# The product of two weights in fp32 instead of three fp32r passes, and its loads in another order

### What does this kernel compute?

```python
# attention with decay, 4 x 8 heads, S = 576, D = 64
scores = scale * q @ k.T + cum[:, :, :, None] - cum[:, :, None, :]   # causal
attn = softmax(scores); x = attn @ v                                 # -> x [2304, 512]
# first feed-forward (w1, w2: 512x1024, w3: 1024x1024, w_out: 1024x512)
x = ((x @ w1) * (x @ w2) @ w3) @ w_out
# RMS norm, then the second (w_gate, w_val: 512x1536, w_out: 1536x512)
xn = x / rms(x) * rms_g
out = (silu(xn @ w_gate) * (xn @ w_val)) @ w_out
```

### Which lines change?

- w3 and w_out are no longer split. The w34 matmuls read them as they were loaded, in fp32: one matmul for each block in place of three fp32r ones (64 in place of 192), each over 512 columns.
- All eight blocks of w3 have a place of their own, so no load waits for a block to come free; they lie in the places of w12 tiles 2 to 5, and w_out in those of 6 and 7.
- In the queue the loads of the second pair (q, k, v) stand ahead of w3 blocks 2 and 3, g and w12 tiles 0 and 1. The wait for the saved cumulative sums moves to the load that reads them. w3 blocks 2 to 7 follow one per slot.
- The w12 splits stand in slots 21 to 29 instead of 6, 8, 20 and 22 to 27.

```diff
-    W12_SLOT = (6, 8, 20, 22, 24, 25, 26, 27)
+    W12_SLOT = (21, 22, 23, 24, 25, 26, 28, 29)
...
-        w3T, w3_raw = [], []
-        for i in range(4):
-            place_i = W_AT + (2 + i) * TILE_B if i < 2 else XS_PLACE + (i - 2) * TILE_B
-            w3T.append(at(f"w3T{i}", [P, 2, FT, P], F32R, place_i)[0])
-            w3_raw.append(at(f"w3_raw{i}", [P, FT * P], F32, place_i + HALF_B)[0])
-        wout, _ = at("wout", [P, FT, 2, DM], F32R, W_AT + 4 * TILE_B)
-        wout_raw, _ = at("wout_raw", [P, FT, 2, DM], F32, W_AT + 4 * TILE_B)
+        w3T = [at(f"w3T{i}", [P, FT, P], F32, W_AT + 2 * TILE_B + i * HALF_B)[0] for i in range(FT)]
+        wout, _ = at("wout", [P, FT, DM], F32, W_AT + 6 * TILE_B)
...
             def load_cum(h):
-                if h >= 2:
-                    sp.wait_ge(score_ps, free_after(h))
+                sp.wait_ge(cum_saved, 16)
+                sp.wait_ge(score_ps, free_after(h))
...
-            load_w3(2)
-            load_w3(3)
-            sp.dma_start(g_col[:, :], g).then_inc(g_in, 16)
-            for t in range(2):
-                load_w12(t)
-            sp.wait_ge(cum_saved, 16)
-
             for s in range(GROUPS):
                 p, grp = divmod(s, 5)
                 if grp == 0 and p >= 1:
@@
                     load_qk(2 * p + 2)
                     load_v(p + 1)
+                if s < FT - 2:
+                    load_w3(s + 2)
+                if s == 2:
+                    sp.dma_start(g_col[:, :], g).then_inc(g_in, 16)
+                if s in (4, 5):
+                    load_w12(s - 4)
...
-                for n in w34_ends(s):
-                    if n + 4 < FT:
-                        load_w3(n + 4)
-                if s in (17, 21):
-
-                    sp.wait_ge(w34_ps, FT if s == 21 else 6)
-                    for t in range(4, FT) if s == 21 else (2, 3):
+                if s in (12, 17, 21):
+
+                    sp.wait_ge(w34_ps, {12: 4, 17: 6, 21: FT}[s])
+                    for t in {12: (2, 3), 17: (4,), 21: (5, 6, 7)}[s]:
                         load_w12(t)
...
             def w34_piece(w):
                 n, quarter = divmod(w, 4)
                 if quarter == 0:
-                    pe.wait_ge(w3T_lo, n + 1)
+                    pe.wait_ge(w3_in[n], 16)
                     if n >= 2:
                         pe.wait_ge(w34_lo, n - 1)
                 for fb in range(2 * quarter, 2 * quarter + 2):
-                    if n == 0:
-                        pe.wait_ge(wout_lo, fb + 1)
-                    for x, (a, b) in enumerate(PASSES):
-                        mm = pe.matmul(ps[:, Y + n % 2, :], w3T[n % 4][:, a, fb, :], wout[:, fb, b, :],
-                                       start=(fb == 0 and x == 0), stop=(fb == FT - 1 and x == 2))
+                    if n == 0 and fb % 4 == 0:
+                        pe.wait_ge(wout_in[fb // 4], 16)
+                    mm = pe.matmul(ps[:, Y + n % 2, :], w3T[n][:, fb, :], wout[:, fb, :],
+                                   start=(fb == 0), stop=(fb == FT - 1))
...
-            def w3T_hi_part(n):      # ScalarE, 128x1024, eight of them; and its VectorE twin w3T_lo_part
-            def wout_hi_part(i):     # ScalarE, 128x512, eight of them; and its VectorE twin wout_lo_part
...
             def weights(s):
-                for i in range(2 * s, 2 * s + 2) if s < 4 else ():
-                    wout_hi_part(i)
-                if s in (0, 2, 4, 6):
-                    w3T_hi_part(s // 2)
                 for n in w34_ends(s - 1):
                     w34_hi_part(n)
-                for n in w34_ends(s - 2):
-                    if n + 4 < FT:
-                        w3T_hi_part(n + 4)
...
             def xs_hi(c):
                 act.wait_ge(x_ready, evacs_to(batches_for(c)))
-                if c == 0:
-                    act.wait_ge(w34_ps, FT)
```

More of the change, by code:

```diff
@@ L131, in fused_kernel @@
         LATE = place[0]
-        xs, XS_PLACE = at("xs", [P, 2, 2, KT, CB], F32R)
+        xs, _ = at("xs", [P, 2, 2, KT, CB], F32R)
         us, _ = at("us", [P, 2, 2, CB], F32R)
@@ L200, in fused_kernel @@
         wout_in = [sem(f"wout_in{i}") for i in range(2)]
-        wout_hi, wout_lo = sem("wout_hi"), sem("wout_lo")
-        w3_in = [sem(f"w3_in{i}") for i in range(4)]
-        w3T_hi, w3T_lo = sem("w3T_hi"), sem("w3T_lo")
+        w3_in = [sem(f"w3_in{i}") for i in range(FT)]
         w34_ps, w34_hi, w34_lo = sem("w34_ps"), sem("w34_hi"), sem("w34_lo")
@@ L268, in load_cum @@
             def load_cum(h):
-                if h >= 2:
-                    sp.wait_ge(score_ps, free_after(h))
+                sp.wait_ge(cum_saved, 16)
+                sp.wait_ge(score_ps, free_after(h))
                 sp.dma_start(kb[64:66, h % 2, :].bitcast(F32), cum_dram[h]).then_inc(cum_in[h % 2], 16)
             def load_w3(n):
-                if n >= 4:
-                    sp.wait_ge(w34_ps, n - 3)
-                sp.dma_start(w3_raw[n % 4][:, :], w3t[n]).then_inc(w3_in[n % 4], 16)
+                sp.dma_start(w3T[n][:, :, :].rearrange("p f n -> p (f n)"), w3t[n]).then_inc(w3_in[n], 16)
             def load_w12(t):
@@ L292, in _ @@
                                  cum_parts[h:h + 1, part, :].bitcast(F32)).then_inc(cum_in[h], 16)
-                sp.dma_start(wout_raw[:, 4 * h:4 * h + 4, LO, :],
+                sp.dma_start(wout[:, 4 * h:4 * h + 4, :],
                              w_out[h * DM:(h + 1) * DM, :].rearrange("(i p) n -> p i n", p=P)).then_inc(wout_in[h], 16)
@@ L674, in copy_o @@
                                    ps[64 - 64 * side:128 - 64 * side, O, c0:c0 + n], ACT.Copy).then_inc(o_copied, 1)
-            def w3T_hi_part(n):
-                act.wait_ge(w3_in[n % 4], 16 * (n // 4 + 1))
-                act.activation(w3T[n % 4][:, HI, :, :].rearrange("p f n -> p (f n)"), w3_raw[n % 4][:, :],
-                               ACT.Copy).then_inc(w3T_hi, 1)
-            def wout_hi_part(i):
-                act.wait_ge(wout_in[i // 4], 16)
-                act.activation(wout[:, i, HI, :], wout_raw[:, i, LO, :], ACT.Copy).then_inc(wout_hi, 1)
             def w34_hi_part(n):
@@ L910, in add_o @@
                         dve.tensor_tensor(x, ps[rows, O, P * side + 64:P * side + 128], x, ALU.add).then_inc(x_ready, 1)
[L912 to L920, removed]
             def w34_lo_part(n):
@@ L927, in weights @@
             def weights(s):
[L928 to L931, removed]
                 for n in w34_ends(s - 1):
                     w34_lo_part(n)
-                for n in w34_ends(s - 2):
-                    if n + 4 < FT:
-                        w3T_lo_part(n + 4)
             def w12_lo_part(t):
```

### What does the profiler show before the change?

One profiled execution on the slowest core, in us unless ns is written; L12 is line 12 of the kernel. 1 busy time (PEld: TensorE's weight loads), 2 busy tenths in 40 slices (PEclk: granted clock), 3 DMA queues, 4 the chain that ended last, 5 costly groups with the idle time before them and its releaser, 6 DMA issues.

```text
span 1036.7 us, 17305 instructions
## 1 busy us (share of the span) xinstructions
PE 992.9 (96%) x6506; PEld 939.9 (91%) x6506; DVE 494.2 (48%) x1220; ACT 426.6 (41%) x1025; POOL 242.5 (23%) x326
## 2 busy tenths in 40 slices
PE   3889979999999999999999999999999999999998
PEld 2767869999999999999999999999999999999997
DVE  7777767666666676653566653211211212212111
ACT  4565656556556565553434442211311312212111
POOL 5555544455444444515300000000000000000000
PEclk9899989999999999999999999999999999999999
DMA  7322321111111111003102310100100100100001
GB/s 280 126 88 82 136 110 62 45 44 62 62 63 62 63 62 53 11 2 92 31 2 82 112 51 1 31 1 1 31 0 0 30 0 0 30 0 8 22 0 31
DMA packets 23786, 51.05 MB, mean 49 GB/s; under 512 B 2092, under 2 KB 11308, under 8 KB 23720
## 3 DMA queue, kind: packets, MB, share of 16 engines
q1 hardware_dynamic: 23720, 50.19, 14.3%
HBM read 45.30 MB, written 4.87 MB: 48 GB/s over the span
## 4 chain that ended last, share of the span: by engine, by line
PE 84%; DVE 6%; ACT 5%; issue 3%; DMA 1%; POOL 0%; SPq 0%; DVEq 0%; ACTq 0%; POOLq 0%
PE ps L602 29%; PE ps L540 18%; PE ps L612 14%; PE ps L555 7%; PE ps L507 4%; PE ps L522 3%; PE ps L481 3%; PE ps L467 3%; PE ps L459 2%; ACT probs L653 2%; DVE probs L874 1%; DMA cum_log_decay<-cum_parts 1%; DVE xs L946 1%; DMA v_raw<-v_l 1%; ACT qa L646 1%
## 5 line engine op out<-in xcount | busy, mean ns | idle before, releaser
L602 PE MATMUL ps<-xc,wtile 128*128 128x384 f32 x1728 | 311.1, 336 | 0.0
L602 PEld LDWEIGHTS ps<-xc,wtile 128*128 128x128 f32 x1728 | 301.6, 188 | 5.1
L540 PE MATMUL ps<-xs,wtile 128*128 128x256 f32 x1728 | 229.8, 286 | 9.9 <-DVE prod L996 4.8
L540 PEld LDWEIGHTS ps<-xs,wtile 128*128 128x128 f32 x1728 | 215.0, 190 | 13.7 <-DVE prod L996 7.6
L1067 DVE TENSOR_TENSOR prod_c<-ps,prod_c 128x384 f32<-128x384 f32 x72 | 40.2, 558 | 293.2 <-PE ps L602 293.2
L612 PE MATMUL ps<-wod,uc 128*128 128x512 f32 x648 | 160.7, 393 | 0.0
L612 PEld LDWEIGHTS ps<-wod,uc 128*128 128x128 f32 x648 | 120.5, 188 | 23.6 <-DVE uc L1070 1.3
L653 ACT ACTIVATE probs<-probs,row_min 128x128 f32<-128x128 f32 (+2 forms) x144 | 83.8, 583 | 126.6 <-DVE row_min L874 126.6
L387 POOL TENSOR_SCALAR probs<-probs,row_inv 128x128 f32<-128x128 f32 (+2 forms) x144 | 81.3, 576 | 226.1 <-DVE row_inv L884 226.0
L555 PE MATMUL ps<-us,w 128*128 128x256 f32 x864 | 116.1, 283 | 1.3 <-DVE us L1000 1.2
L555 PEld LDWEIGHTS ps<-us,w 128*128 128x128 f32 x864 | 107.9, 189 | 2.9 <-DVE us L1000 1.9
(11 more groups left out here) (84 smaller groups left out, 1050.8 us busy)
## 6 DMA issues: line engine op xcount, KB each, us to landing
qk_raw<-qk SPq DMA_DIRECT2D x32, 608.0 KB, 3.9
w_raw<-w_gv SPq DMA_DIRECT2D x12, 512.0 KB, 3.4
v_raw<-v_l SPq DMA_DIRECT2D x16, 320.0 KB, 4.3
out<-act_T SPq DMA_DIRECT2D x18, 256.0 KB, 2.7
w_raw<-w3t SPq DMA_DIRECT2D x8, 512.0 KB, 5.6
w_raw<-w SPq DMA_DIRECT2D x8, 512.0 KB, 5.5
wo_raw<-wo SPq DMA_DIRECT2D x12, 256.0 KB, 2.6
wout_raw<-w_out SPq DMA_DIRECT2D x2, 1024.0 KB, 6.9
```

Of the source, the lines that this page charges most:

```text
L540: mm = pe.matmul(ps[:, up_bank(n), j * CB:(j + 1) * CB], up_w(t, a, j, kt), xs[:, c % 2, b, kt, :], start=(kt == 0 and x == 0), stop=(kt = ...
L602: mm = pe.matmul(ps[:, slot + j, 0:CC], up_w(t, a, j, kt), xc[:, b, kt, :], start=(kt == 0 and x == 0), stop=(kt == KT - 1 and x == 2))
```

### What were the times without the change?

| | |
|---|---|
| time, median of 3 | 1039.5 us (1038.64 to 1039.8) |
| profiled execution, its time / its span | 1038.62 / 1036.7 us |
| TensorE busy | 992.9 us, 96% |
| VectorE, ScalarE, GpSimd busy | 494.2, 426.6, 242.5 us |
| mean granted clock | 0.992 of full |
| w34 matmuls (L522) | 23.1 to 125.7 us |
| first stage B matmuls (L540) | 136.5 us |

### What was expected?

In slots 2 to 21 it took almost only TensorE to bind from about 70 us, and transfers and hi/lo splits before. Cost +8 and gain -11.5 gave about 3.5 us less: 1036 us, 8 in 10 between 1029 and 1045.

### Faster or slower?

Faster: a run takes 0.55% less time than it did.

The changed kernel takes 1034.4 us (median of five, 1033.1 to 1035.1) against 1039.5: a ratio of 0.9945, with a 95% interval of 0.9932 to 0.9959, or 5.1 us less. The profiled execution took 1033.08 us; its span is 1030.8 us, 5.9 less than before.

The account below looks back on a forecast made before the run.

Parts of the forecast that it names:

- The price of one product: w34 on TensorE: an fp32 product takes four clocks per column, 0.85 us for 512 columns, 55 us for 64 products.
- The share of the price that arrives: Slots 2 to 21: of about 11 us more TensorE work, slots before 70 us hide part; 7 to 9 reach the chain.
- The gain ahead of stage B: Slots 2 to 21: splits off the chain, a low clock avoided and earlier v together save 11 to 12 us.
- splits of 2.5, 1.3, 1 and 1 us: w3 splits on VectorE (2.5, 1.3) and ScalarE (about 1 each) leave the chain; with the w12 splits about 8 us.
- two w12 splits of 1.3: The two w12 splits on the chain, 1.3 us each, move behind; counted within the gain of about 8 us.
- a low clock of 1.5: A stretch of 12 matmuls took 4.3 instead of 2.8 us at a low clock after idling; some 1.5 us gained.
- The queue: The second pair's v lands at 29 us behind 2.5 MB of weights; going first saves perhaps 2 to 3 us.
- the step that what is won up to stage B arrives undiminished: Behind slots 2 to 21 TensorE is nearly full until the end, so gains or losses there reach the end whole.
- The strongest case against: TensorE already bounds nearly every slot: all 11 us arrive, only 4 to 6 return, 1045 us; no chance of its own.

### Why was the prediction right, and which of its terms were off?

The forecast was 1036 us, 3.5 less than before, from 8 us of cost and 11.5 of gain. The kernel takes 1034.4, 5.1 less. Direction and mechanism held; the sizes did not. In the profiled executions (5.9 us less) the cost is 11 us, the gain ahead of stage B 20, and behind the start of stage B (the first feed-forward) 3.5 us are lost that the forecast put at nothing. That the sum came within 2 us is in part luck: a gain short by some 9 us stands against a cost and a loss short by 3 and 3.5.

**The main cause.** The product w34 = w3 @ w_out in fp32 takes the splits of w3 and w_out off ScalarE and VectorE, and these splits had made TensorE wait in slots 2 to 21. It costs TensorE 11 us and gains more: alone, with the old queue order and the w12 splits in their old slots, it made the kernel 3.7 us faster (ratio 0.9964, 0.9952 to 0.9977). Everything but the fp32 product gained nothing (1041.7 us, ratio 1.0011). The change has two other parts. The queue order adds 5 to 7 us of gain (ratio 0.9893 against 0.9964 with the old w12 slots, 0.9945 against 0.9994 with the new), but only beside the fp32 product; part of that is clock, since the runs with the old order and the new slots spread from 1037.3 to 1041.5 us and only those at the lower mean clocks reached 1040. The moved w12 splits take about 5 us away (3 with the old queue order: ratio 0.9994 against 0.9964).

**The price of one product was right.** I took four clocks per column from the sum of squares and estimated 0.85 us for each of 64 products; it is 0.86 (two instructions of 0.43 us). By the Trainium skill ("FP8 and Floating Point Precision", TensorE Precision Notes), true fp32 takes "4 passes through PE array", and the trace agrees in sum: 4 x 512 columns in 0.86 us are 2.4 columns per ns, with the granted clock at its 2.4 GHz level.

**The share of the price that arrives was too low.** I let the slots before 70 us hide part of the 11 us, and counted 8. Nearly all of it arrives: with the price brought down to that of three fp32r passes by shorter matmuls, 10.8 us of instructions, stage B started 10.4 us earlier and the kernel took 1025.2 us (ratio 0.9857 against 0.9945). The slip was to judge the hiding by the engines' load of before, when the same change takes that load away. VectorE's share of the w34 stretch fell from 76% (77.5 of 102.6 us) to 63%, and not one wait of TensorE was left.

**The gain ahead of stage B was far too low.** I listed pieces of the chain (splits of 2.5, 1.3, 1 and 1 us, two w12 splits of 1.3, a low clock of 1.5, the queue 2 to 3) and came to 11 to 12 us (as listed they add up to 12 to 13). By the traces it is 20: stage B starts 9.4 us earlier although TensorE has 11 us more to do. Three pieces make it up. TensorE's first w34 matmul starts 3.3 us earlier (19.8 against 23.1 us): in slot 0 ScalarE had waited 1.7 us for w_out to land, to split it and a w3 block, and VectorE made 3.3 us of remainders after it, ahead of the minimum over the scores (`row_min`) for which TensorE then waited 4.3 us. Inside the w34 stretch its 10.8 us of idle time (102.6 less 91.8 us busy) all go. The remaining 6 us, an estimate, are TensorE's pace: it is busy only 4.5 us longer there (96.3 against 91.8) with 11 us more to do. Before, the granted clock was 0.55 from 35 to 40 us and 0.66 from 60 to 65 (0.95 over the stretch, 1.00 after the change), both times after TensorE had been idle; this is the term that I had put at 1.5 us. The longest waits read "for row_min": the splits stand in VectorE's order ahead of it, so the wait carries another instruction's name.

**The queue was priced too low, and by the wrong reason.** I had the second pair's v waiting behind 2.5 MB of weights, for 2 to 3 us. What held it longest was the queue's wait for the saved sums, 8.4 us from 13.1 to 21.5: v was asked for at 21.9 us and is now at 14.3. Its own transfer was not the gain, since it took 7.1 us before and takes 9.2 now; GpSimd starts on it at 23.6 instead of 29.0 us. With the old order put back in the changed kernel, stage B started 5.1 us later and the kernel took 1040.1 us. Without the fp32 product the new order is worth nothing (1038.2 us beside 1038.9, ratio 0.9994): the split of w_out makes TensorE wait in the same place, 2.6 us where 2.8 had been.

**What failed outright was the step that what is won up to stage B arrives undiminished.** I took the w12 splits as free once they were moved behind the w34 stretch, since TensorE is nearly full there. It is not full at slot 23 and behind slot 29. There ScalarE and VectorE run the chain of a new pair's heads, and a split of 1 us on one and 1.2 to 1.7 on the other, put into that chain, lengthens TensorE's wait, behind slot 29 from 1.3 to 3.0 us (read from the traces; no run moved one split alone). With the old slots put back the changed kernel took 1029.5 us (ratio 0.9893, 0.9870 to 0.9915), and 901.0 us followed stage B's start in place of 903.8. Over all eight kernels measured it is 900.2 to 901.0 us with the old slots and 903.8 to 906.8 with the new ones. In slots 6 and 8, where I had booked the removal as a gain, the two splits cost little once the others are gone: stage B started 0.8 us earlier with them put back, not later.

**The strongest case against did not come.** It was that TensorE already bounds nearly every slot, so that the 11 us arrive and only 4 to 6 come back, for 1045 us. The first half is what happened. The second was wrong, since TensorE had been idle for 10.8 us in that stretch, had started it 3.3 us later than now, and had run part of it at the low clock.

### What carries over to other kernels?

When a change lightens engines that the bound one waits for, price its added work in full: the waits in which it might have hidden go with the same edit. Two waits that end near each other pay only together, so an edit that gives nothing alone (the queue order) may be worth some 5 us beside another. Work moved "to where the main engine is full" needs the slot checked, not the average: look for the slots in which the main engine still waits (here those where a new pair of heads begins), and keep moved work out of these.

### What did the runs show of the hardware?

- A hole in TensorE's work can cost twice. At 180 to 185 us one kernel's TensorE was busy for 1.96 of 5 us, and the granted clock of the next 5 us was 0.52, so mostly the 1.2 GHz level. The changed kernel has a hole with the same busy time (1.96 of 5 us, 175 to 180 us) and kept 1.00 behind it. The Trainium skill says ("TensorE: Matmul & The Clock Gate", Part 1): "the default state is throttled, and activity releases the throttle". The trace agrees that the low level follows idling. No run here shows what decides between two holes so alike.
- This spreads the times of one kernel: with the new queue order alone the runs went from 1036.1 us at a mean clock of 0.995 to 1040.7 at 0.989, nearly as much as the whole change gains. So three single runs could have shown either sign for it.
- A transfer of 144 KB, the saved sums, took 8.4 us while 2 MB and more of weights were under way beside it, longer than a w_out half of 1 MB issued before it (median of the two 6.9). That it is the neighbours that slow it was not tried apart.
